# A banded attention and two MLPs on one core: the loads' issue points and the engine that computes the route

## The chip, the cores and the metric
One core of a Trainium2 chip. The metric is device time in microseconds (us) of one execution; lower is better. All arithmetic is fp32 or fp32r.

## What is computed
Attention over 2 batches of 8 heads, 768 tokens, head size 64, with a band and a few global keys, then an MLP with SoLU and a layer norm, then an MLP with a leaky ReLU:
```python
rel = pos[:, None] - pos[None, :]
is_global = pos[None, :] < int(n_global)            # n_global = 8
is_local = (rel >= 0) & (rel < int(n_local))        # n_local = 96
scores = scale * q @ k.T + bias                     # bias = -slope[h] * distance
a = softmax(where(is_global | is_local, scores, -1e9))
x = (a @ v)                                         # 1536 x 512
h = x @ w_in; solu = h * softmax(h)                 # 512 -> 1024
x = (layernorm(solu) * g_ln) @ w_out                # 1024 -> 512
h = x @ w1;  g = max(h, 0) + alpha * min(h, 0)      # 512 -> 2048
out = g @ w2                                        # 2048 -> 512
```
n_local and n_global are inputs of the kernel (`limits`). Where they lie within 97 and 8, the fast path runs; otherwise a general one. With the inputs given here it is the fast one.

## The kernel before
The work of each engine is written out by hand, one block for each engine, with semaphores between them.

**Attention.** The heads are taken in pairs (8 pairs, PAIRS), and each pair in three steps of 256 queries (PER_PAIR = 3), so 24 steps (STEPS). Step m on TensorE (PE) is `scores(m)` (L478, matmuls L500), `values(m - 4)` (L521, L534) and `transposes(m - 2)` (L505, L517), 8, 8 and 16 matmuls in the program, the first two counted twice in the profile. DVE adds the bias and takes the maxima (`maxes`, L1012), ACT the exponentials (L724), DVE the inverse sums (`inverses`: den L1020, inv L1023), POOL multiplies by them (`normalise`, L429), and DVE and ACT carry the transposed probabilities (L1028, L732) and the results (L1039) out of PSUM. In steps 22 and 23 the first up-projections (L575) are woven in. The first steps hold matmuls that only keep PE busy (`keep_busy`, L615); 24 of them are its warm-up ahead of everything.

**The splits.** The MLPs multiply fp32 matrices as a high and a low fp32r part. POOL makes both (`split`: L387 and L390). Which split of w_in follows which normalise is a table, `IN_AT` (L434): after steps 5, 7, 9, 11, 13, 14, 16 and 17; those of the first x follow steps 19 and 20 (`X_AT`). Those of w_out (`split_out`) follow the last normalise and wait also for `vec_in` (gcol, acol).

**The route.** DVE builds the tables of distances (`tables`, L984), in which `limits()` (L904) turns the limits into two numbers, lim (L911). POOL then computes from lim whether they are within reach (`route_of_limits`, L361 to L377: clamp, compare, combine) and sets route_ready. PE (L618), ACT (L796) and DVE (L1052) wait for that, read route into a register (TENSOR_LOAD) and branch. The first scores lie behind that branch. DVE reads it behind the tables and the first bias (L1002).

**The loads.** All of them are issued by SyncE (SP) in program order. Ahead of the loops: the limits, q and k of pair 0 in three pieces (first_in), and q and k of pair 1. `load_qk(u)` (L261) and `load_v(u)` (L269) write into rings of four buffers (DEEP), and wait only for the buffer to be free: for the scores, or the values, of pair u - 4. v is three transfers: 48 rows with what precedes each window, 4 rows of global keys for all six tiles, and 64 rows of the windows themselves. `load_weights` (L281) takes a quarter of w_in or w_out. Otherwise nothing paces SP between `s_done` 1 and the loads of w1, which wait for the last result of the attention (L312). TensorE reads q and k of pair u from step 3u on, ACT copies k's global columns at step 3u - 1 (`glob_keys`, L754), and v of pair u is read at step 3u + 4.

Of the kernel before, what the change touches and what calls it, by code (L numbers as in the profile page):

```python
# [5 lines left out]
def attention_then_two_mlps(nc, q, k, v, limits, w_in, w_out, g_ln, w1, w2, alpha, out):  # L6

    f32, f32r, i32 = mybir.dt.float32, mybir.dt.float32r, mybir.dt.int32
    ALU = mybir.AluOpType
# [3 lines left out]
    P = 128  # L13


    PAIRS, _, S = q.shape
    D = P // 2
    DM = w_in.shape[0]
# [13 lines left out]
    GLOB = 8  # L32
# [4 lines left out]
    LOCAL_MAX = BEFORE[0] + 1  # L37
    STEPS = UNITS // 2
    PER_PAIR = TILES // 2
# [36 lines left out]
    PARTS = 4  # L76
# [10 lines left out]
    with ctx:  # L87
        def small(name, shape, dt=f32):
            return ctx.enter_context(nc.sbuf_tensor(name, shape, dt))

        def sem(name):
            return ctx.enter_context(nc.semaphore(name))
# [3 lines left out]
        lim_high = small("lim_high", [P, 2])  # L96
        lim = small("lim", [P, 2])
        clamped = small("clamped", [P, 2])
        in_reach = small("in_reach", [P, 2])
        route = small("route", [P, 1], i32)  # L100
        g_part_i = small("g_part_i", [P, 1], i32)
        g_part = small("g_part", [P, 1])
# [7 lines left out]
        gcol = small("gcol", [P, K1])  # L110
        acol = small("acol", [P, K2])
# [17 lines left out]
        def at(name, off, shape, dt=f32):  # L129
            return nc.alloc_sbuf_tensor_at(name, shape, dt, offset=base + off)  # L130
# [14 lines left out]
        wi_raw = at("wi_raw", M1 + 16384, [P, KD, F1])  # L145
        wo_raw = at("wo_raw", M1 + 49152, [P, K1, DM])
# [61 lines left out]
        lim_in, vec_in = sem("lim_in"), sem("vec_in")  # L208
# [4 lines left out]
        wi_in, wo_in, w1_in, w2_in = ([sem(f"{w}_in{n}") for n in range(PARTS)] for w in ("wi", "wo", "w1", "w2"))  # L213
        lim_step, route_step, route_ready = sem("lim_step"), sem("route_step"), sem("route_ready")
# [11 lines left out]
        s_done, max_done, exp_done = sem("s_done"), sem("max_done"), sem("exp_done")  # L226
# [16 lines left out]
        def wait(eng, s, value):  # L243

            if value > 0:
                eng.wait_ge(s, value)

        def regions(u):

            return kT[:, u % DEEP, REG:].rearrange("p (r c) -> p r c", c=REG)  # L250
# [8 lines left out]
        @block.sync  # L259
        def _(sp):  # L260
            def load_qk(u):  # L261
                par = u % DEEP

                wait(sp, s_done, PER_PAIR * (u - DEEP + 1))
                sp.dma_start(qT[:, par, :], q[u, :, :]).then_inc(qk_in[par], 16)
                sp.dma_start(regions(u)[:, :, GLOB:REG], k[u, :, :].rearrange("p (t n) -> p t n", n=P))\
                  .then_inc(qk_in[par], 16)

            def load_v(u):  # L269
                par = u % DEEP  # L270

                wait(sp, pv_done, PER_PAIR * (u - DEEP + 1))
                vu = v[u, :, :, :, :]
                r = BEFORE[0] // 2
                sp.dma_start(vw[0:r, par, 1:TILES, :, :], vu[HALF - r:HALF, 0:TILES - 1, :, :])\
                  .then_inc(v_in[par], 16)
                sp.dma_start(vw[r:r + GLOB // 2, par, :, :, :],
                             vu[0:GLOB // 2, 0:1, :, :].to_broadcast([GLOB // 2, TILES, 2, P])).then_inc(v_in[par], 16)
                sp.dma_start(vw[r + GLOB // 2:ROWS, par, :, :, :], vu).then_inc(v_in[par], 16)

            def load_weights(raw, w, arrived, n):  # L281
                kk = raw.shape[1] // PARTS
                sp.dma_start(raw[:, kk * n:kk * (n + 1), :],
                             w[P * kk * n:P * kk * (n + 1), :].rearrange("(k p) n -> p k n", p=P))\
                  .then_inc(arrived[n], 16)

            sp.dma_start(lim_i[:, :], limits).then_inc(lim_in, 16)
            for m in range(PER_PAIR):
                toks = slice(2 * P * m, 2 * P * (m + 1))
                sp.dma_start(qT[:, 0, toks], q[0, :, toks]).then_inc(first_in[m], 16)  # L290

            sp.wait_ge(first_in[0], 32)
            load_qk(1)
            sp.wait_ge(s_done, 1)
            load_v(0)
            load_weights(wi_raw, w_in, wi_in, 0)
            for u in range(1, PAIRS):
                if u + 1 < PAIRS:
                    load_qk(u + 1)
                load_v(u)  # L300
                if u < PARTS:
                    load_weights(wi_raw, w_in, wi_in, u)
            sp.dma_start(gcol[:, :], g_ln).then_inc(vec_in, 16)
            sp.dma_start(acol[:, :], alpha).then_inc(vec_in, 16)
            for n in range(PARTS):
                load_weights(wo_raw, w_out, wo_in, n)

            def load_w1(n):
                sp.dma_start(w1_raw[:, n, :, :],
                             w1[:, QF * n:QF * (n + 1)].rearrange("(k p) n -> p k n", p=P)).then_inc(w1_in[n], 16)  # L310

            sp.wait_ge(x_ready, STEPS)  # L312
            for n in range(QUARTERS - 1):
                load_w1(n)

            sp.wait_ge(h_done, 2 * GROUPS)
            for n in range(PARTS):
                load_weights(w2_raw, w2, w2_in, n)

            sp.wait_ge(tr_done, 4 * GROUPS)  # L320
            load_w1(QUARTERS - 1)
            for g in range(CGROUPS):
                for t in range(CTILES):
                    sp.wait_ge(ostg_ready, CTILES * g + t + 1)
                    sp.dma_start(out[CT * g + P * t:CT * g + P * (t + 1), :], ostg[:, t, :]).then_inc(out_sent[t], 16)
            for n in range(CTILES):
                sp.wait_ge(out_sent[n], 16 * CGROUPS)

        @block.gpsimd
        def _(pool):  # L330
# [27 lines left out]
            nc.gpsimd.iota(rel_i[one, 1, WIN + BEFORE[0] + GLOB:TW], pattern=[[1, HALF]], base=0,  # L358
                           channel_multiplier=0).then_inc(iota_done, 1)

            def route_of_limits():  # L361

                pool.wait_ge(lim_step, 2)
                nc.gpsimd.tensor_scalar(clamped[:, 0:1], lim[:, 0:1], 1.0, float(LOCAL_MAX), ALU.max, ALU.min)
                nc.gpsimd.tensor_scalar(clamped[:, 1:2], lim[:, 1:2], 0.0, float(GLOB), ALU.max, ALU.min)\
                    .then_inc(route_step, 1)
                pool.wait_ge(route_step, 1)
                for n in range(2):
                    last = nc.gpsimd.tensor_scalar(in_reach[:, n:n + 1], clamped[:, n:n + 1], lim[:, n:n + 1], None,
                                                   ALU.is_equal)  # L370
                last.then_inc(route_step, 1)
                pool.wait_ge(route_step, 2)
                nc.gpsimd.tensor_scalar(route[:, :], in_reach[:, 0:1], in_reach[:, 1:2], 1.0,
                                        ALU.mult, ALU.is_lt)\
                    .then_inc(route_ready, 1)

            route_of_limits()  # L377

            pool.wait_ge(bias_made, 1)
            nc.gpsimd.iota(g_key_i[:, :], pattern=[[1, S]], base=0, channel_multiplier=0).then_inc(g_iota_done, 1)  # L380
# [514 lines left out]
        def _(dve):  # L895
# [8 lines left out]
            def limits():  # L904
# [7 lines left out]
                    .then_inc(lim_step, 1)  # L912
                dve.wait_ge(lim_step, 2)

            def general_keys():

                dve.wait_ge(g_iota_done, 2)
                nc.vector.tensor_copy(g_part[:, :], g_part_i[:, :])
                nc.vector.tensor_copy(g_key[:, :], g_key_i[:, :]).then_inc(g_key_step, 1)
                dve.wait_ge(g_key_step, 1)  # L920
                nc.vector.tensor_scalar(g_rel[:, :], g_key[:, :], -1.0, g_part[:, :], ALU.mult, ALU.add)
                nc.vector.tensor_scalar(g_glob[:, :], g_key[:, :], lim[:, 1:2], None, ALU.is_lt)\
                    .then_inc(g_key_step, 1)
                dve.wait_ge(g_key_step, 2)
# [129 lines left out]
            with dve.If(general == 1):  # L1054
                general_keys()
                with dve.Fori(0, B) as b:
                    general_batch(b)
# [159 lines left out]
```

## Time and profile before

| | |
|---|---|
| median of 3 runs | 502.03 us (502.0 to 503.25) |
| the profiled execution's own time | 502.61 us |
| its span | 500.7 us |
| mean granted clock of TensorE | 0.993 |
| busy: PE, DVE, ACT, POOL | 486.8, 261.6, 143.1, 184.3 us |
| chain that ended last, share of PE | 90% |
| moved by DMA | 27.91 MB |

The span is what the profile shows of the program, from its first to its last instruction; the execution's own time has some 2 us around it. A row of the timeline gives the start and length of a group of like instructions, then in brackets how long the engine had been idle before it and what released it; "issue" is idle time in which it waited for nothing that the profile shows. The clock is a share of TensorE's full speed.

### The profile page before, as it was taken

The numbers are of one execution on the slowest core, as the hardware profiler recorded it, in microseconds if no ns is written. First come the engines' busy times: TensorE is split into PE (matmuls) and PEld (weight loads), VectorE is DVE, ScalarE is ACT, GpSimd is POOL, SyncE is SP. The second block draws the span as 40 slices with busy tenths as digits, with TensorE's granted clock in tenths as the row PEclk, the third lists the DMA queues.
The fourth block names the chain that finished last, engine by engine and source line by source line (L and its number), as shares of the span: only waits on it lengthen the run. The fifth ranks groups of instructions, "written<-read, shape, count | busy, mean of one in ns | idle before, by whom it ended". The sixth has DMA issues, their size and how long they took to land.

```text
span 500.7 us, 8553 instructions
## 1 busy us (share of the span) xinstructions
PE 486.8 (97%) x3320; PEld 414.4 (83%) x3320; DVE 261.6 (52%) x686; ACT 143.1 (29%) x363; POOL 184.3 (37%) x261
## 2 busy tenths in 40 slices
PE   6999899999999999999999999999999999999997
PEld 5877677889898989898888888888888888888885
DVE  5988686768584757564344433433433343343341
ACT  3786675342414232332111111121111112111112
POOL 5677786999996020203999400000000000000000
PEclk8999899999999999999999999999999999999999
DMA  5999850060000000082000000020000002000002
GB/s 148 291 259 226 184 171 1 1 253 1 2 1 0 1 2 1 6 329 86 0 1 0 0 2 0 1 84 1 0 0 1 0 2 84 1 0 2 0 0 85
DMA packets 17210, 27.91 MB, mean 56 GB/s; under 512 B 1488, under 2 KB 8208, under 8 KB 17168
## 3 DMA queue, kind: packets, MB, share of 16 engines
q1 hardware_dynamic: 16352, 26.95, 18.6%
q8 instruction: 27, 0.44, 0.4%
q10 hardware_dynamic: 816, 0.39, 0.3%
q14 instruction: 15, 0.12, 0.1%
HBM read 24.20 MB, written 3.15 MB: 55 GB/s over the span
## 4 chain that ended last, share of the span: by engine, by line
PE 90%; DVE 4%; issue 2%; ACT 2%; POOL 1%; POOLq 0%; DVEq 0%; ACTq 0%
PE bank L695 26%; PE bank L677 26%; PE bank L575 12%; PE bank L602 12%; PE bank L534 5%; PE bank L517 5%; PE bank L500 3%; PE bank L587 2%; ACT pr L724 1%; DVE stats L1080 1%; DVE solu L1073 1%; ACT eb L805 0%; DVE b_nmx L1061 0%; DVE lnl L1111 0%; DVE corr L1098 0%
## 5 line engine op out<-in xcount | busy, mean ns | idle before, releaser
L1160 DVE TENSOR_SCALAR gw<-bank,acol 128x512 f32<-128x512 f32 x48 | 36.0, 750 | 158.6 <-PE bank L677 158.6
L876 ACT ACTIVATE gh<-gw 128x512 fp32r<-128x512 f32 x48 | 30.4, 633 | 216.2 <-DVE gw L1162 216.2
L677 PE MATMUL bank<-xh,w1h 128*128 128x512 f32 x192 | 74.9, 390 | 0.0
L677 PE MATMUL bank<-xl,w1h 128*128 128x512 f32 x192 | 74.7, 389 | 0.0
L677 PE MATMUL bank<-xh,w1l 128*128 128x512 f32 x192 | 74.7, 389 | 0.0
L695 PE MATMUL bank<-w2h,gh 128*128 128x512 f32 x192 | 74.7, 389 | 0.0
L695 PE MATMUL bank<-w2l,gh 128*128 128x512 f32 x192 | 74.7, 389 | 0.0
L695 PE MATMUL bank<-w2h,gl 128*128 128x512 f32 x192 | 74.7, 389 | 0.0
L602 PE MATMUL bank<-lnh,woh 128*128 128x256 f32 x192 | 54.4, 283 | 0.1
L602 PE MATMUL bank<-lnl,woh 128*128 128x256 f32 x192 | 54.3, 283 | 0.0
L602 PE MATMUL bank<-lnh,wol 128*128 128x256 f32 x192 | 54.3, 283 | 0.0
L724 ACT ACTIVATE pr<-sb,nmx 128x168 f32<-128x168 f32 x96 | 40.6, 424 | 24.8 <-DVE nmx L1012 23.6
L429 POOL TENSOR_SCALAR pr<-pr,inv 128x168 f32<-128x168 f32 x96 | 38.5, 421 | 22.7 <-DVE inv L1023 22.7
L695 PEld LDWEIGHTS bank<-w2h,gl 128*128 128x128 f32 x192 | 36.1, 188 | 7.5
L695 PEld LDWEIGHTS bank<-w2l,gh 128*128 128x128 f32 x192 | 36.0, 188 | 7.5
L677 PEld LDWEIGHTS bank<-xl,w1h 128*128 128x128 f32 x192 | 36.1, 188 | 7.4
L677 PEld LDWEIGHTS bank<-xh,w1l 128*128 128x128 f32 x192 | 36.0, 188 | 7.5
L695 PEld LDWEIGHTS bank<-w2h,gh 128*128 128x128 f32 x192 | 36.0, 188 | 7.4
L677 PEld LDWEIGHTS bank<-xh,w1h 128*128 128x128 f32 x192 | 36.1, 188 | 7.3
L602 PEld LDWEIGHTS bank<-lnh,woh 128*128 128x128 f32 x192 | 36.8, 192 | 0.7 <-issue 0.5
L602 PEld LDWEIGHTS bank<-lnl,woh 128*128 128x128 f32 x192 | 36.8, 192 | 0.2
L387 POOL CAST xh<-x_or_spare 128x512 fp32r<-128x512 f32 x24 | 15.2, 632 | 59.1 <-ACT x_or_spare L826 59.1
(99 smaller groups left out, 825.1 us busy)
## 6 DMA issues: line engine op xcount, KB each, us to landing
w_raw<-in_moe_w_in SPq DMA_DIRECT2D x4, 1024.0 KB, 6.5
w_raw<-in_moe_w_out SPq DMA_DIRECT2D x4, 1024.0 KB, 9.2
vw<-in_v SPq DMA_DIRECT2D x8, 384.0 KB
out<-ostg SPq DMA_DIRECT2D x12, 256.0 KB, 2.1
qT<-in_q SPq DMA_DIRECT2D x7, 384.0 KB, 12.1
kT<-in_k SPq DMA_DIRECT2D x7, 384.0 KB, 14.3
wi_raw<-in_moe_w_in SPq DMA_DIRECT2D x4, 512.0 KB, 10.6
wo_raw<-in_moe_w_out SPq DMA_DIRECT2D x4, 512.0 KB, 6.5
```

What stands on the lines that cost most here:

```text
L387: nc.gpsimd.tensor_copy(hi, raw).then_inc(whi_done, 1)
L429: last = nc.gpsimd.tensor_scalar(p, p, inv[:, m % 2, 2 * e + j:2 * e + j + 1], 1.0, ALU.mult, ALU.mult)
L500: last = nc.tensor.matmul(sps(m, e, j)[HALF * c:HALF * (c + 1), :], qT[dims, par, P * i + HALF * c:P * i + HALF * (c + 1)], kT[dims, par, ...
L517: last = nc.tensor.transpose(ptps[c][0:n, e, j, h, :], pr[rows, first:first + 2 * n - 1:2], ident[rows, rows])
L534: last = nc.tensor.matmul(ops[m % 2][D * j:D * (j + 1), e, :], vw[0:ROWS, par, i, j, D * h:D * (h + 1)], pT[0:ROWS, m % 2, e, j, h, :], st ...
L575: last = nc.tensor.matmul(hps[t][:, 512 * n:512 * (n + 1)], x, w[:, kk, 512 * n:512 * (n + 1)], start=(kk == 0 and x is hi and w is wih), ...
L602: last = nc.tensor.matmul(x2ps[m // 2][:, GT * n:GT * (n + 1)], w[:, kk, P * m:P * (m + 1)], y[:, kk, :], start=(kk == 0 and w is woh and ...
L677: last = nc.tensor.matmul(gps[n % 4], w[:, q, kk, P * c:P * (c + 1)], x, start=(kk == 0 and w is w1h and x is hi), stop=(kk == KD - 1 and ...
L695: last = nc.tensor.matmul(ops2[t], y[n % GRING][:, P * t:P * (t + 1)], w[:, f, :], start=(f == 0 and y is gh and w is w2h), stop=(f == K2 ...
L724: last = nc.scalar.activation(window(n, j), sb[:, n % RING, j, :], ACT.Exp, bias=nmx[:, n % RING, j:j + 1], scale=-1.0, accum_out=rsum[:, ...
L876: nc.scalar.activation(gh[n % GRING][:, :], gw[:, n % 2, :], ACT.Copy).then_inc(gh_ready, 1)
L1160: nc.vector.tensor_scalar(dst, src, 0.0, acol[:, f:f + 1], ALU.min, ALU.mult).then_inc(gneg_done, 1)
```

## The change
Two edits. SP's loop over pairs becomes a loop over the steps: behind the scores of each step it issues what belongs to it, v of pair u at part 0, q and k of pair u + 2 at part 1, a quarter of w_in at part 2 of the first four pairs (gcol and acol at that of the fifth), and a quarter of w_out with each of the last four steps. And the route is computed by DVE inside `limits()`, ahead of the rest of the tables, in four operations in place of five.
```diff
@@ SP
-            sp.wait_ge(s_done, 1)
-            load_v(0)
-            load_weights(wi_raw, w_in, wi_in, 0)
-            for u in range(1, PAIRS):
-                if u + 1 < PAIRS:
-                    load_qk(u + 1)
-                load_v(u)
-                if u < PARTS:
+
+            for m in range(STEPS):
+                sp.wait_ge(s_done, m + 1)
+                u, part = divmod(m, PER_PAIR)
+                if part == 0:
+                    load_v(u)
+                if part == 1 and u + 2 < PAIRS:
+                    load_qk(u + 2)
+                if part == 2 and u < PARTS:
                     load_weights(wi_raw, w_in, wi_in, u)
-            sp.dma_start(gcol[:, :], g_ln).then_inc(vec_in, 16)
-            sp.dma_start(acol[:, :], alpha).then_inc(vec_in, 16)
-            for n in range(PARTS):
-                load_weights(wo_raw, w_out, wo_in, n)
+                if part == 2 and u == PARTS:
+                    sp.dma_start(gcol[:, :], g_ln).then_inc(vec_in, 16)
+                    sp.dma_start(acol[:, :], alpha).then_inc(vec_in, 16)
+                if m >= STEPS - PARTS:
+                    load_weights(wo_raw, w_out, wo_in, m - STEPS + PARTS)
@@ POOL
-            def route_of_limits():
-
-                pool.wait_ge(lim_step, 2)
-                nc.gpsimd.tensor_scalar(clamped[:, 0:1], lim[:, 0:1], 1.0, float(LOCAL_MAX), ALU.max, ALU.min)
-                nc.gpsimd.tensor_scalar(clamped[:, 1:2], lim[:, 1:2], 0.0, float(GLOB), ALU.max, ALU.min)\
-                    .then_inc(route_step, 1)
...
-                nc.gpsimd.tensor_scalar(route[:, :], in_reach[:, 0:1], in_reach[:, 1:2], 1.0,
-                                        ALU.mult, ALU.is_lt)\
-                    .then_inc(route_ready, 1)
-
-            route_of_limits()
@@ DVE, at the end of limits()
                 dve.wait_ge(lim_step, 2)
+
+                nc.vector.tensor_scalar(clamped[:, 0:1], lim[:, 0:1], 1.0, float(LOCAL_MAX), ALU.max, ALU.min)
+                nc.vector.tensor_scalar(clamped[:, 1:2], lim[:, 1:2], 0.0, float(GLOB), ALU.max, ALU.min)\
+                    .then_inc(route_step, 1)
+                dve.wait_ge(route_step, 1)
+                nc.vector.tensor_tensor(beyond[:, :], clamped[:, :], lim[:, :], ALU.not_equal).then_inc(route_step, 1)
+                dve.wait_ge(route_step, 2)
+                nc.vector.tensor_tensor(route[:, :], beyond[:, 0:1], beyond[:, 1:2], ALU.max).then_inc(route_ready, 1)
```
DVE at the start of the program, in the tables, before the change (far is a mask of the global columns, tab holds distance and mask, L1053 reads the route):
```order
L990 SCALAR_TENSOR_TENSOR tab<-rel_i 128x336
L909 SCALAR_TENSOR_TENSOR lim_high<-lim_i 128x2
L911 SCALAR_TENSOR_TENSOR lim<-lim_high,lim_i 128x2
L992 TENSOR_SCALAR far<-rel_i,lim 128x336
L993 TENSOR_SCALAR tab<-tab,lim 128x336
L994 SCALAR_TENSOR_TENSOR tab<-tab,lim,far 128x336
L1002 SCALAR_TENSOR_TENSOR bias<-tab 128x336 x2
L1053 TENSOR_LOAD route
```
The same place with the change:
```order
L983 SCALAR_TENSOR_TENSOR tab<-rel_i 128x336
L894 SCALAR_TENSOR_TENSOR lim_high<-lim_i 128x2
L896 SCALAR_TENSOR_TENSOR lim<-lim_high,lim_i 128x2
L900 TENSOR_SCALAR clamped<-lim 128x1
L901 TENSOR_SCALAR clamped<-lim 128x1
L904 TENSOR_TENSOR beyond<-clamped,lim 128x2
L906 TENSOR_TENSOR route<-beyond 128x1
L985 TENSOR_SCALAR far<-rel_i,lim 128x336
L986 TENSOR_SCALAR tab<-tab,lim 128x336
L987 SCALAR_TENSOR_TENSOR tab<-tab,lim,far 128x336
L995 SCALAR_TENSOR_TENSOR bias<-tab 128x336 x2
L1046 TENSOR_LOAD route
```
The four operations of the route stand between lim and far; the others keep their order.

SP's queue from the v of pair 0 on, before (vw is v, wi_raw a quarter of w_in; only the first of these rows waits for scores):
```order
L275 DMA vw<-in_v 48x1280
L277 DMA vw<-in_v 4x6x256
L279 DMA vw<-in_v 64x1536
L283 DMA wi_raw<-in_moe_w_in 128x1024
L265 DMA qT<-in_q 128x768
L266 DMA kT<-in_k 128x6x128
L275 DMA vw<-in_v 48x1280
L277 DMA vw<-in_v 4x6x256
L279 DMA vw<-in_v 64x1536
```
The same place with the change; now the first row of v, that of qT and that of wi_raw each wait for the scores of their step:
```order
L275 DMA vw<-in_v 48x1280
L277 DMA vw<-in_v 4x6x256
L279 DMA vw<-in_v 64x1536
L265 DMA qT<-in_q 128x768
L266 DMA kT<-in_k 128x6x128
L283 DMA wi_raw<-in_moe_w_in 128x1024
L275 DMA vw<-in_v 48x1280
L277 DMA vw<-in_v 4x6x256
L279 DMA vw<-in_v 64x1536
```
The quarter of w_in went behind q and k. At the end of the queue the quarters of w_out moved from behind all the loads of attention to among the last v:
```order
-L283 DMA wo_raw<-in_moe_w_out 128x2x512 x4
-L309 DMA w_raw<-in_moe_w_in 128x4x512 x3
+L283 DMA wo_raw<-in_moe_w_out 128x2x512 x3
+L311 DMA w_raw<-in_moe_w_in 128x4x512 x3
```
One of the four stands further up, ahead of the last v; the rows of w1 (here w_raw from in_moe_w_in) differ only in their line.

## Rows read from the trace of the kernel before

**Rows 1.** Page, section 2, 40 slices of the span: TensorE's granted clock, busy share of the DMA engines
```profile
PEclk8999899999999999999999999999999999999999
DMA  5999850060000000082000000020000002000002
```

**Rows 2.** Table by stretches: length, busy us (x instructions) per engine, clock, DMA share, GB/s
```profile
12.00:80.00 68.00, 62.28 (x1007) 50.79 (x1006) 56.86 (x263) 49.60 (x202) 52.07 (x105) 0.97 0.84 210
80.00:200.00 120.00, 119.86 (x849) 107.12 (x848) 79.85 (x216) 40.91 (x74) 75.18 (x81) 1.00 0.08 28
```

**Rows 3.** Timeline of PE, 26 to 80 us: start, length, group [idle before <-releaser]
```profile
28.06 0.33 PE L517 MATMUL bank<-ident,pr 64*84 64x64 f32 x2 [0.20 <-issue]
...
36.47 0.54 PE L534 MATMUL bank<-pT,vw 116*64 116x128 f32 x5 [0.87 <-issue]
...
39.71 1.08 PE L517 MATMUL bank<-ident,pr 64*84 64x64 f32 x16
...
42.48 1.08 PE L517 MATMUL bank<-ident,pr 64*84 64x64 f32 x16
...
44.95 0.58 PE L500 MATMUL bank<-kT,qT 64*64 64x168 f32 x9 [0.94 <-issue]
...
46.48 1.08 PE L517 MATMUL bank<-ident,pr 64*84 64x64 f32 x16
...
52.12 0.43 PE L517 MATMUL bank<-ident,pr 64*84 64x64 f32 x4
54.82 0.87 PE L517 MATMUL bank<-ident,pr 64*84 64x64 f32 x12 [2.27 <-issue]
...
61.28 1.08 PE L517 MATMUL bank<-ident,pr 64*84 64x64 f32 x16
...
79.19 1.08 PE L517 MATMUL bank<-ident,pr 64*84 64x64 f32 x16 [0.60 <-ACT pT L732]
```

**Rows 4.** Table by stretches: between two stops, and behind the last one
```profile
28.06:35.60 7.54, 7.46 (x125) 5.92 (x124) 6.60 (x28) 5.68 (x24) 5.97 (x12) 1.00 1.06 271
56.40:58.30 1.90, 1.90 (x21) 1.57 (x18) 1.41 (x11) 1.12 (x5) 1.41 (x4) 0.50 0.40 129
```

**Rows 5.** Page, section 3, DMA queue with the instructions: packets, MB, share of 16 engines
```profile
q8 instruction: 27, 0.44, 0.4%
```

**Rows 6.** DMA queues in the window 33.6 to 33.8 us, columns as rows 5
```profile
q8 instruction: 1, 0.02, 39.1%
```

**Rows 7.** DMA queues in the window 56.6 to 56.8 us
```profile
q8 instruction: 1, 0.02, 31.3%
```

**Rows 8.** Chain of waits that ended last, 4.6 to 9.1 us: start, length, what
```profile
4.69 0.17 DVE lim L911
...
7.64 1.45 issue
```

**Rows 9.** Timeline of DVE and PE, 6 to 11 us
```profile
6.22 0.93 DVE L1002 SCALAR_TENSOR_TENSOR bias<-tab 128x336 f32<-128x336 f32 x2
...
9.09 2.52 PE L500 MATMUL bank<-kT,qT 64*64 64x168 f32 x32 [2.97 <-issue]
...
10.54 0.33 DVE L1012 CUSTOM_DVE_ANT_0 sb<-bank,bias 128x168 f32<-128x168 f32 x1 [3.39 <-PE bank L500]
```

**Rows 10.** DMA packets and issues, 14 to 56 us: KB each, median us to landing
```profile
DMA packets 7037, 10.68 MB, mean 254 GB/s; under 512 B 457, under 2 KB 5104, under 8 KB 7029
...
kT<-in_k SPq DMA_DIRECT2D x5, 384.0 KB, 14.8
```

**Rows 11.** Timeline of POOL and DVE, 63 to 80 us
```profile
63.56 1.56 POOL L429 TENSOR_SCALAR pr<-pr,inv 128x168 f32<-128x168 f32 x4 [1.30 <-DVE inv L1023]
...
65.75 1.27 POOL L390 TENSOR_TENSOR wil<-wi_raw,wih 128x512 fp32r<-128x512 f32 x1
...
65.85 1.20 DVE L1020 TENSOR_SCALAR den<-rsum 128x5 f32<-128x5 f32 x1
...
79.98 1.56 POOL L429 TENSOR_SCALAR pr<-pr,inv 128x168 f32<-128x168 f32 x4
```

More of the change, by code:

```diff
@@ L98, in attention_then_two_mlps @@
         clamped = small("clamped", [P, 2])
-        in_reach = small("in_reach", [P, 2])
+        beyond = small("beyond", [P, 2])
         route = small("route", [P, 1], i32)
@@ L359, in _ @@
                            channel_multiplier=0).then_inc(iota_done, 1)
-            def route_of_limits():
-                pool.wait_ge(lim_step, 2)
-                nc.gpsimd.tensor_scalar(clamped[:, 0:1], lim[:, 0:1], 1.0, float(LOCAL_MAX), ALU.max, ALU.min)
-                nc.gpsimd.tensor_scalar(clamped[:, 1:2], lim[:, 1:2], 0.0, float(GLOB), ALU.max, ALU.min)\
-                    .then_inc(route_step, 1)
[L367 to L372, printed above, removed]
-                nc.gpsimd.tensor_scalar(route[:, :], in_reach[:, 0:1], in_reach[:, 1:2], 1.0,
-                                        ALU.mult, ALU.is_lt)\
-                    .then_inc(route_ready, 1)
-            route_of_limits()
             pool.wait_ge(bias_made, 1)
```

## The prediction

> **What bounds the kernel now.** I read the page first, for the slices of the span. TensorE (PE) is busy in nine tenths or more of nearly every slice; the granted clock dips twice, in the first slice and in the fifth, and the DMA engines are full in slices 2 to 5 and nearly idle after [rows 1]. A table by stretches says the same in time: from 12 to 80 us PE is busy 62.28 of 68.00 us, from 80 to 200 us 119.86 of 120.00 [rows 2]. So what can be won lies before 80 us; behind it PE is the bound, everything waits for PE, and a shift of the attention stage is passed on unchanged.
>
> The timeline of PE shows where the 5.7 us go. A step (scores of m, values of m-4, transposes of m-2) takes 2.77 us when nothing holds PE: the transposes begin at 39.71 and at 42.48. But PE stops four times in the middle of a group whose operands are all there: before 28.06 (0.20 us), 36.47 (0.87), 44.95 (0.94) and 54.82 (2.27), released by "issue", by nothing that the profile shows [rows 3]. Between two stops it executes the same amount each time: 125 matmuls and 124 weight loads in 7.54 us, with the DMA engines at 1.06 [rows 4]. A constant count of instructions means instruction fetch. One queue carries 27 packets of instructions, 0.44 MB, so 16 KB each [rows 5]. One such packet starts between 33.6 and 33.8 and takes 39.1% of 0.2 us of 16 engines, 1.25 us; it ends near 34.95, and PE resumes 1.5 us later, at 36.47 [rows 3, 6]. PE had resumed from the stop before at 28.06: from there to the packet's start are 5.6 us. After the last stop, when the loads happened to run dry (DMA 0.40 [rows 4]), the same interval is 54.82 to about 56.7, 1.9 us, and the packet takes 1.0 us (31.3%) [rows 7]. So a block is run in about 7.55 us, and its successor needs 5.6 + 1.25 + 1.5 = 8.4 us while the load queue is deep, and 1.9 + 1.0 + 1.6 = 4.5 us while it is empty. The stops are the difference between 8.4 and 7.55. My reading is that the deep queue of loads delays PE's instructions.
>
> The Trainium skill, page "Runtime: NRT & Kernel Launch", section "Instruction fetch mechanics", says that instructions come in blocks of 16 KiB, 256 instructions, and that crossing a boundary is mostly hidden. The block size fits 125 + 124 and a few waits; "mostly hidden" does not fit the stop of 2.27 us. If it did hold here, the second term below would be nothing.
>
> **Part 1: the route on VectorE (DVE).** The last limit is written at 4.86, POOL then takes four small operations, and the chain of waits has 1.45 us of "issue" from 7.64, in which PE reads the route and branches [rows 8]. PE's warm-up had ended at 9.09 - 2.97 = 6.12 [rows 9]. On DVE the four operations are of the kind of lim (0.17 us [rows 8]); with a wait each costs about 0.2 us, so the route is there near 5.5, before the warm-up ends. The gate moves from 7.64 to 6.12: 1.5 us. The first scores then start near 7.6 and, at the same pace as before (9.09 to 10.54), end near 9.0. What the move costs: the tables wait about 0.65 us, the first bias ends near 7.8 in place of 7.15 [rows 9]. DVE then reads the route as well. The trace has no row for that read on DVE; it lies between nothing and the 2.9 us from 7.64 to 10.54. With PE's 1.45 us, the nearest row, DVE is ready near 9.2. I take 1.4 us gained. Ends: DVE's read takes 2.9 us, and 0.2 us is lost; or the clock, no longer left idle for 2.97 us, stays up, the first scores take half as long, and 2.2 us are gained. POOL loses four operations at a time when it only waits for the bias: nothing.
>
> **Part 2: the order and pace of the loads.** The bytes are the same, and the descriptors too (v remains three transfers of 240, 24 and 384 KB). What moves is when SP issues them. Before, SP runs ahead until a buffer is not free, and k lands 14.8 us after its issue at 254 GB/s [rows 10]: that is the queue's depth. After, each step's scores release one batch: v (648 KB), then q and k of the pair after next (768 KB), then a quarter of w_in (512 KB). At 254 GB/s these take 2.6, 3.1 and 2.1 us, 7.8 us in the 8.3 us of three steps. The engines stay some 94% busy up to step 11 and fall to about 70% then, but the backlog never exceeds about one batch, 3 us, and averages 1.4. Four stops are priced from the starts of the transposes [rows 3]: the third is 46.48 - 42.48 - 2.77 = 1.23 us (0.29 over its idle time, for the pipeline to fill); the fourth, with the slow clock behind it (0.50 from 56.40 to 58.30 [rows 4]), is 61.28 - 52.12 - 2 x 2.77 = 3.62; the first two are their idle time and 0.3 each, 0.5 and 1.2. Together 6.5 us. A block is late only if the wait for the packet passes 7.55 - 1.25 - 1.5 = 4.8 us. Between 1.9 (empty) and 5.6 (deep), a backlog of 1.4 to 3 us gives 3 to 5 us. I take 0.4 us of stops left; the ends are nothing and all 6.5.
>
> Where the stops go, **what is late next is POOL**. Its normalise takes 1.56 us a step, a split after it some 1.9 more, with 0.3 us of waiting 3.8 in all. From the normalise at 63.56 to that at 79.98, five steps, four of them with a split, it took 16.42 us where PE wants 13.85; and a den of DVE takes 1.20 us (65.85) as it lies beside POOL's subtraction (65.75, 1.27 us) [rows 11]. PE lost 1.4 us to this already: from 39.71 to 79.19, twelve steps, are 39.48 us, 6.24 over 12 x 2.77, of which the third and fourth stop are 4.85 [rows 3]. Steps 13 and 14, with a split each, stood inside the fourth stop; without it they put POOL behind by 0.9 us, and the alternating splits of steps 5 to 11 by 0.5 (3.8 + 1.9 against 5.54, three or four times). I take 1.2 us given back; ends 0 and 2.5.
>
> Lateness of data: v issued behind scores 3u is read behind scores 3u+4, 11.1 us later; k issued behind scores 3u+1 is read by ACT four steps later as well. With a backlog under 3 us and 3 us of own transfer, they land after 6 to 7 us. I cost this at nothing; the cover is 4 us. w_out is issued with steps 20 to 23, its first use on POOL is behind the last normalise and two splits of x: nothing. wi parts are issued behind steps 2, 5, 8, 11 and split from steps 5, 9, 13, 16: nothing. SP has nothing else queued before w1, which waits for x_ready as before.
>
> **Sum.** Own time of the profiled execution 502.61; 1.4 + (6.5 - 0.4 - 1.2) = 6.3 us less gives 496.3. The median shown is 502.03, 0.6 below that execution, so I predict 495.7.
>
> **The rivals.**
> A, *the fetch doesn't care about depth.* If only whether a load is pending counts, and not how many, then the engines at 94% leave stops 1 to 3 (2.9 us) and half of the fourth (1.8). Gained 1.4 + 1.8, some 0.3 given back: 2.9, so 499.1. Against it: 1.9 against 5.6 us is more than one packet's turn, as a packet of 16 KB itself takes 1.25 us. For it: never did the trace before have a shallow queue that was busy. The Trainium skill speaks for it: "DMA: Bandwidth & Descriptors", section "Queues, rings and completion order", has each engine take turns between its queues packet by packet, by which a deep queue would delay another no more than a shallow one. Chance 0.2.
> B, *no measurable difference.* The stops stay and DVE's late tables eat the start, or POOL, at 3.28 us a step in its crowded stretch [rows 11], gives the rest back: -0.2 + 6.5 - 6.5 = -0.2, so 502.2. Chance 0.08.
> C, *slower: the data come late.* Each k now has about 11 us; before it took 14.8 [rows 10]. If a k still takes that, ACT's copy and then PE wait 3.7 us for each of six pairs, 22 us: 495.7 + 22 = 518. It decides from 11 us on; a lateness of 1.1 us per pair eats the gain. Against it: 14.8 us is time spent behind earlier batches, which aren't there any more. Chance 0.07.
> The forecast as it stands keeps 0.65.
>
> **Range and chances.** The forecast's own terms run from -0.2 to 2.2 and from 2.5 to 6.5 us, so roughly 493.3 to 498. Taking in A gives 493.3 to 500. A measurement here tells about 0.3% (1.5 us) from no change: under 500.5 is faster. The forecast and A lie there: 0.85; same 0.08; slower 0.07.
>
> **What would show it.** Right: PE's first scores near 7.6 us; no PE stop of over 0.5 us by "issue" between 12 and 80 us; landing times of k near 6 us in place of 14.8; the clock at 1.00 from 12 us on; the transposes that began at 79.19 near 73; POOL with hardly a gap from steps 13 to 20. Wrong: stops every 8.4 us as before (A), waits of ACT's kT copy or of PE for DMA (C), or a DVE that reads the route only after 10 us.

## The result, and the profile after

| | before | with the change |
|---|---|---|
| median | 502.1 us (502.0 to 503.25, 4 runs) | 493.4 us (493.35 to 493.41, 4 runs) |
| the profiled execution's own time, span | 502.61, 500.7 us | 493.41, 491.6 us |

The ratio is 0.9821, with a 95% interval of 0.9804 to 0.9839: faster by 8.7 us (1.8%), where 6.3 were forecast. The direction and both places were as predicted; the forecast gain was 2.4 us too small, and 493.4 us lies just inside the lower end of the range, 493.3. Across all the runs shown below, the kernel before gave between 499.8 and 503.8 us; the four runs of the changed one lie within 0.06 us.

The slices of the page, TensorE's clock and the share of the DMA engines, answer to [rows 1]:

```profile
PEclk9999999999999999999999999999999999999999
DMA  6887651330000000461000000020000002000002
```

No dip of the clock is left. The DMA engines are less full in the second to the fifth slice, and have work in the seventh and eighth, which held next to nothing before: the same bytes, later. The table by stretches (length, busy us of PE, PEld, DVE, ACT, POOL, clock, DMA share, GB/s) answers to [rows 2]:

```profile
12.00:80.00 68.00, 66.06 (x1050) 53.98 (x1050) 56.96 (x271) 51.86 (x211) 56.20 (x115) 1.00 0.70 202
80.00:200.00 120.00, 119.85 (x816) 107.67 (x813) 79.55 (x206) 41.27 (x66) 73.87 (x72) 1.00 0.07 27
```

Between 12 and 80 us PE is busy 66.06 us in place of 62.28, and the stretch behind is as full as it was. The timeline of PE (start, length, group, in brackets the idle time before it and what released it) answers to [rows 3, 9]:

```profile
6.96 1.37 PE L485 MATMUL bank<-kT,qT 64*64 64x168 f32 x32 [0.15 <-issue]
...
24.80 1.08 PE L502 MATMUL bank<-ident,pr 64*84 64x64 f32 x16
...
27.56 1.08 PE L502 MATMUL bank<-ident,pr 64*84 64x64 f32 x16
...
33.10 1.08 PE L502 MATMUL bank<-ident,pr 64*84 64x64 f32 x16
...
36.31 1.08 PE L502 MATMUL bank<-ident,pr 64*84 64x64 f32 x16 [0.37 <-issue]
...
39.08 1.08 PE L502 MATMUL bank<-ident,pr 64*84 64x64 f32 x16
...
69.58 1.08 PE L502 MATMUL bank<-ident,pr 64*84 64x64 f32 x16
71.03 0.70 PE L560 MATMUL bank<-wih,xh 128*128 128x512 f32 x2 [0.37 <-POOL xl L375]
```

The first scores begin at 6.96, not at 9.09. The transposes of step 4 begin at 24.80 and from there each step takes 2.77 us but for one, 33.10 to 36.31. Twelve steps, from 36.31 to 69.58, take 33.27 us, which is 12 x 2.77 = 33.24; before, the same twelve took 39.48. None of the four stops is left; the 0.37 us before 36.31 lie ahead of a group and not inside it, and the last wait of the stage is 0.37 us of the first up-projection, for POOL's xl.

The start, in the timeline of DVE, answers to [rows 8, 9]:

```profile
5.34 0.16 DVE L906 TENSOR_TENSOR route<-beyond 128x1 int32<-128x1 f32 x1
...
6.75 0.93 DVE L995 SCALAR_TENSOR_TENSOR bias<-tab 128x336 f32<-128x336 f32 x2
...
8.44 0.33 DVE L1005 CUSTOM_DVE_ANT_0 sb<-bank,bias 128x168 f32<-128x168 f32 x1 [0.77 <-PE bank L485]
```

The route is written at 5.50. PE's first scores follow 1.46 us later; DVE's first maxima stand at 8.44 in place of 10.54, 2.10 us sooner.

DMA packets and issues from 12 to 44 us (KB each, median us from issue to landing) answer to [rows 10]:

```profile
DMA packets 4906, 7.65 MB, mean 239 GB/s; under 512 B 324, under 2 KB 3492, under 8 KB 4899
...
kT<-in_k SPq DMA_DIRECT2D x3, 384.0 KB, 5.3
```

k lands 5.3 us after its issue in place of 14.8: a load no longer waits behind many others.

### The profile page after: what moved, and what is told of

Same layout as the page of the kernel before. It is cut to its first block, busy times and chain, and to the rows that moved or that the text cites. A ratio compares the mean times of both kernels' runs of the same rounds, so it can differ in the third digit from the quotient of the medians.

```text
span 491.6 us, 8561 instructions
## 1 busy us (share of the span) xinstructions
PE 483.9 (98%) x3320; PEld 412.7 (84%) x3320; DVE 259.6 (53%) x690; ACT 142.8 (29%) x363; POOL 181.8 (37%) x256
## 4 chain that ended last, share of the span: by engine, by line
PE 85%; DVE 5%; POOL 5%; ACT 3%; issue 2%; DVEq 0%; ACTq 0%; POOLq 0%
PE bank L680 27%; PE bank L662 26%; PE bank L560 12%; PE bank L587 12%; POOL pr L414 3%; PE bank L519 2%; ACT pr L709 2%; PE bank L502 2%; PE bank L572 2%; PE bank L485 1%; PE bank L600 1%; POOL wil L375 1%; DVE sb L1005 1%; DVE den L1013 1%; DVE stats L1073 1%
```

## The experiments

Two theories were tried against each other. **Depth:** a deep queue of loads delays the blocks of PE's instructions, and the stops are that delay. **A:** any pending load does it. Besides, the two parts of the change were taken apart.

**e1_route_only**: the kernel before with the DVE part alone.
```diff
                 dve.wait_ge(lim_step, 2)
+                nc.vector.tensor_scalar(clamped[:, 0:1], lim[:, 0:1], 1.0, float(LOCAL_MAX), ALU.max, ALU.min)
...
-            route_of_limits()
```


> The kernel before with the route on VectorE alone; the loads as before. Theory (two independent terms: 2.1 us at the start, about 7 us from the stops of TensorE): first scores near 6.96 us as in the changed kernel, first maxima near 8.44, and the stops by issue stay (some 4 us idle between 12 and 80 us), 502.1 - 2.1 = 500.0 us. Rival (the start matters only because it shifts the fetches against the loads): the stops change by more than 1 us in sum, time outside 499.3 to 500.7.

Measured: 497.02 us (495.27 to 500.22, 9 runs), ratio 0.9912 (0.9881 to 0.9943). The start moved as expected, by 2.1 us, but the median fell by 5.0. In its profiled execution (495.36 us) PE shows:

```profile
6.97 1.37 PE L482 MATMUL bank<-kT,qT 64*64 64x168 f32 x32 [0.90 <-issue]
...
26.37 0.32 PE L499 MATMUL bank<-ident,pr 64*84 64x64 f32 x2 [0.57 <-issue]
...
34.58 0.54 PE L516 MATMUL bank<-pT,vw 116*64 116x128 f32 x5 [0.82 <-issue]
```

Two stops are there in the same groups as before, 2 and 5 matmuls ahead of their end, so at the same instruction (compare 28.06 and 36.47 in [rows 3]); the third and the long fourth are not. So the rival held: how the fetches fall against the loads changes with the start, and with it the number and length of the stops, from run to run by 5 us. The two terms are not independent while the queue is deep. That the fall of the fetches against the loads differs in the other executions too is argued from their times; one execution is in the profile.

**e2_loads_only**: the changed kernel with `route_of_limits` back on POOL.
```diff
-                nc.vector.tensor_tensor(route[:, :], beyond[:, 0:1], beyond[:, 1:2], ALU.max).then_inc(route_ready, 1)
+            route_of_limits()
```


> The changed kernel with the route computed by GpSimd as before. Theory: first scores near 9.1 us, no stop by issue over 0.3 us between 12 and 80 us, 493.4 + 2.1 = 495.5 us. Rival (the loads' pace needs the early start): stops come back, over 497 us.

Measured: 496.04 us (495.99 to 496.18), ratio 0.9874 (0.9844 to 0.9903). The first scores, and the longest wait of PE in the attention from 12 us on:

```profile
9.09 2.02 PE L503 MATMUL bank<-kT,qT 64*64 64x168 f32 x32 [2.45 <-issue]
...
49.79 1.08 PE L520 MATMUL bank<-ident,pr 64*84 64x64 f32 x16 [0.42 <-ACT pT L735]
```

No group is interrupted any more: the waits that are left from 12 us on, 0.42 us at most, stand at the start of a group. So the rival fails: the paced loads need no early start, and a start 2.1 us later does not bring the stops back. The loads alone bring 6.0 us and take the spread away; the route brings 2.6 on top of them. It is half a microsecond more than the 2.1 at the start; that half is in the steps of the timeline (one of 3.26 us up to 49.79 which the changed kernel doesn't have), and what causes it is open.

**e3_ahead3**, **e9_ahead1**, **e10_ahead6**: the changed kernel with SP three, one and six steps ahead. Order, bytes and descriptors are the same; what differs is how early each load is issued, and so how deep the queue is. The diff is that of three ahead; the others have 1 and 6 in the place of its last 3.
```diff
-                sp.wait_ge(s_done, m + 1)
+                sp.wait_ge(s_done, max(1, m + 1 - 3))
```


> The changed kernel, but SyncE may issue three steps ahead: one more batch of each kind is in the queue. Same order, same bytes. Depth theory: the backlog goes from about 3 to 8 us and stays, since 7.8 of 8.3 us are needed to drain; the wait for a block of instructions is again 5 us or more, TensorE stops once each 2.7 steps for 0.5 to 1 us up to about 45 us; 495 to 498 us. Rival A (only the order and the pace of the kinds matter, or whether a load is pending, not how many): no stop, 493.4 us.

> The changed kernel with SyncE one step ahead. Depth theory: backlog about 5.5 us at the most in place of 3; the wait for a block of instructions stays under the 4.8 us that a block leaves, or passes it now and then: at most a stop or two of a few tenths, 493.4 to 494.5 us. Rival A: 493.4, as for three ahead, which it has failed.

> The changed kernel with SyncE six steps ahead. Depth theory: the queue is full to the end of the q and k loads as in the kernel before; stops up to beyond 45 us and a longer one possible, 496 to 499 us with a spread of some us. Rival (what delays the instructions saturates at the depth of three ahead): 497.2 as there, with the same spread.

| SP ahead by | k lands after, 12 to 44 us | median (runs) | ratio to before |
|---|---|---|---|
| 0 (the change) | 5.3 us | 493.4 (493.35 to 493.41) | 0.9821 |
| 1 | 8.9 us | 494.28 (494.25 to 495.93) | 0.9846 |
| 3 | 15.3 us | 497.2 (495.28 to 498.39) | 0.9904 |
| 6 | 16.1 us | 498.66 (496.86 to 499.81) | 0.991 |

The landing times, from the DMA issues of 12 to 44 us of one, three and six ahead:

```profile
kT<-in_k SPq DMA_DIRECT2D x4, 384.0 KB, 8.9
```

```profile
kT<-in_k SPq DMA_DIRECT2D x4, 384.0 KB, 15.3
```

```profile
kT<-in_k SPq DMA_DIRECT2D x4, 384.0 KB, 16.1
```

PE's timeline with one ahead:

```profile
26.08 0.32 PE L502 MATMUL bank<-ident,pr 64*84 64x64 f32 x2 [0.31 <-issue]
```

with three ahead:

```profile
24.81 0.97 PE L502 MATMUL bank<-ident,pr 64*84 64x64 f32 x14
26.09 0.32 PE L502 MATMUL bank<-ident,pr 64*84 64x64 f32 x2 [0.30 <-issue]
...
34.40 0.54 PE L519 MATMUL bank<-pT,vw 116*64 116x128 f32 x5 [0.85 <-issue]
```

and with six ahead, with the table by stretches behind the second stop:

```profile
26.76 0.32 PE L502 MATMUL bank<-ident,pr 64*84 64x64 f32 x2 [1.01 <-issue]
...
36.08 0.88 PE L519 MATMUL bank<-pT,vw 116*64 116x128 f32 x5 [1.92 <-issue]
```

```profile
36.00:40.00 4.00, 3.92 (x49) 2.95 (x51) 1.97 (x9) 1.68 (x7) 1.19 (x5) 0.57 1.09 248
```

The stops are back at the same instructions, one of 0.31 us at one ahead; the second is 0.85 us long at three ahead and 1.92 at six, and behind the latter the clock was 0.57 of full speed from 36 to 40 us. Depth is the cause, shown by undoing it alone. Rival A expected no stop and 493.4 us for one and three ahead, and fails. From three to six ahead the landing time hardly grows at first, but the queue stays deep for longer: the one k issued from 44 to 56 us lands after 10.4 us at three ahead and 14.7 at six. Whether six ahead is slower than three is not shown: their runs overlap (495.28 to 498.39 and 496.86 to 499.81), and the rival that the delay saturates stays possible.

The traces also have the packets of instructions, those of the queue of [rows 5]. In windows of 0.2 us, the first from the changed kernel (34.2 to 34.4 us), the second from three ahead (31.4 to 31.6 us):

```profile
q8 instruction: 1, 0.02, 29.2%
```

```profile
q8 instruction: 1, 0.02, 46.5%
```

The table sets the start of such a packet, to 0.1 us, against the moment at which PE last passed the boundary of a block. That moment is the end of the stop; where there is no stop, it is an estimate from the start of the group and the place of the instruction in it.

| kernel | PE passes the boundary | packet starts | delay | PE idle at the next boundary |
|---|---|---|---|---|
| before | 28.06, 36.47, 44.95 | 33.6, 42.1, 51.7 | 5.6, 5.6, 6.8 us | 0.87, 0.94, 2.27 us |
| route only (e1) | 26.37, 34.58 | 31.7, 39.3 | 5.3, 4.7 us | 0.82 us, none |
| six ahead | 26.76, 36.08 | 32.9, 41.8 | 6.1, 5.7 us | 1.92 us, none |
| three ahead | 26.09, 34.40 | 31.4, 38.3 | 5.3, 3.9 us | 0.85 us, none |
| one ahead | 26.08 | 30.3 | 4.2 us | none |
| the change | about 25.7, 32.8, 40.4 | 25.8, 34.3, 43.2 | 0.1, 1.5, 2.8 us | none |

A delay of 5.3 us or more is followed by a stop, one of 4.7 or less is not; the prediction's bound of 4.8 us lies between. The one exception, 5.7 us at six ahead, falls in the stretch with the slow clock, in which PE needs longer for its block. So the time is lost before the packet starts, and a deep queue makes that time longer.

**e5_busy_shallow**: the changed kernel with more to load, so that the engines stay full with a short queue. The added 192 KB pieces are read by nothing.
```diff
+                if part == 2 and u < PARTS:
+                    if u > 0:
+                        sp.wait_ge(fill_in, 16 * u)
+                    sp.dma_start(filler[:, :], w_out[0:P, 0:384]).then_inc(fill_in, 16)
```


> The changed kernel with 192 KB more to load behind steps 2, 5, 8 and 11 (a piece of w_out into memory that nothing reads), so that the loads need 8.5 us of the 8.3 us of three steps: the DMA engines stay full to about 40 us, with never more than one or two batches in the queue. Depth theory: no stop of TensorE over 0.4 us by issue, time 493.4 to 494.2. Rival A (a pending load delays the instructions, however few are pending): stops 1 to 3 come back, 495.3 us or more.

Measured: 493.85 us (493.81 to 493.94), ratio 0.9828 (0.9802 to 0.9853). The table by stretches, and all of PE's waits from 20 to 70 us:

```profile
12.00:44.00 32.00, 30.45 (x516) 25.02 (x516) 29.09 (x138) 26.42 (x109) 25.14 (x54) 1.00 0.96 267
```

```profile
36.28 1.08 PE L509 MATMUL bank<-ident,pr 64*84 64x64 f32 x16 [0.36 <-issue]
...
53.41 1.08 PE L509 MATMUL bank<-ident,pr 64*84 64x64 f32 x16 [0.45 <-issue]
```

The DMA engines are busy 0.96 of the time in place of 0.84, and no group is interrupted: both waits stand at the start of a group of transposes. A packet of instructions starts at 34.2, about 1.4 us after PE passes the boundary at some 32.8, as in the changed kernel. Rival A fails: stops 1 to 3 stay away. The Trainium skill, page "DMA: Bandwidth & Descriptors", section "Queues, rings and completion order", has each engine take turns between its queues packet by packet; by that alone three ahead should have been as fast as none ahead, and it is 3.8 us slower. What in the path holds the packet back until it starts these runs don't show.

**e4_warm16**: the changed kernel with a shorter warm-up.
```diff
-        WARM_UP = 24
+        WARM_UP = 16
```


> The changed kernel with 16 warm-up transposes in place of 24. Theory G (TensorE reads the route while its queued warm-up still runs, so that the gate is route ready at 5.50 plus 1.45): first scores stay near 6.95 us with an idle gap of 1.5 us before them, the first maxima stay near 8.4, time 493.4 within 0.3 us unless the clock drops. Theory W (the read comes behind the warm-up's end and costs 0.15 us): first scores near 5.3 to 5.6 us, maxima bounded by VectorE near 8.4.

Measured: 493.48 us (493.45 to 493.5), ratio 0.9822 (0.9793 to 0.9851).

```profile
1.52 3.68 PE L600 MATMUL bank<-ident 128*128 128x128 f32 x16 [1.52 <-POOL ident L335]
...
6.91 2.52 PE L485 MATMUL bank<-kT,qT 64*64 64x168 f32 x32 [1.72 <-issue]
...
8.44 0.33 DVE L1005 CUSTOM_DVE_ANT_0 sb<-bank,bias 128x168 f32<-128x168 f32 x1 [0.77 <-PE bank L485]
```

The warm-up ends at 5.20, and the first scores still begin at 6.91. They take 2.52 us, as before the change, in place of 1.37, and yet the first maxima stand at 8.44 as with the change: the faster scores are not what the start gains by. Theory G holds: the gate is the route at 5.50 plus 1.45 us, and the sequencer reads it while its queued matmuls still run.

**e6_splits**, **e7_limits_first**, **e8_limits_warm20_splits**: what is left of the two other terms. The first diff is the splits', the second moves the limits.
```diff
-            IN_AT = {5: 0, 7: 1, 9: 2, 11: 3, 13: 4, 14: 5, 16: 6, 17: 7}
-            X_AT = {19: 0, 20: 1}
+            IN_AT = {5: 0, 7: 1, 9: 2, 10: 3, 12: 4, 13: 5, 15: 6, 17: 7}
+            X_AT = {18: 0, 20: 1}
```
```diff
+                limits()
                 dve.wait_ge(iota_done, 4)
                 nc.vector.scalar_tensor_tensor(near, r, -float(2 ** 20), r, ALU.mult, ALU.max)
-                limits()
```


> The changed kernel with the splits spread: after steps 5, 7, 9, 10, 12, 13, 15, 17, those of x after 18 and 20. Theory (GpSimd still costs what its crowded steps push TensorE back, 0.4 us before step 8 and 0.4 us at the first up-projection): the wait of the first up-projection for xl goes, 493.4 - 0.4 to 0.8 = 492.6 to 493.0. Rival (the splits' place costs nothing, or the denominators beside them cost as much wherever they stand): 493.3 to 493.5.

> The changed kernel with the limits and the route ahead of the first table, in the gap in which VectorE waits for GpSimd's iotas. Theory: route ready near 4.3 us in place of 5.5, the first bias ends near 6.95 in place of 7.67; TensorE's first scores stay near 6.95, bounded now by its warm-up (24), the first maxima come near 7.8 in place of 8.44: 493.4 - 0.6 = 492.8. Rival: VectorE's own read of the route, not the bias, holds the maxima and moves less: 493.1 to 493.4.

> Both of the edits before, and a warm-up of 20. Theory: first scores near 6.0 us, first maxima near 7.7, no wait for xl: 493.4 - 0.75 - 0.6 = 492.0. Rival (what is gained at the start is lost again to the splits, since GpSimd is the bound up to step 20): 492.6 to 492.9.

Measured: 493.09 (493.05 to 493.12), ratio 0.9812 (0.9787 to 0.9838); 492.98 (492.94 to 493.36), 0.9813 (0.9787 to 0.9839); both with a warm-up of 20: **492.33** (492.21 to 492.35), 0.9798 (0.9772 to 0.9823). The differences from the change are 0.3, 0.4 and 1.1 us. The intervals of the ratios overlap, and the changed kernel was not timed beside these three, so that the times alone don't show the first two; each has its counterpart in the timeline. The spread splits remove PE's wait of 0.37 us for xl and leave that of 0.36 before step 8, so one of the two waits that its theory named. DVE with the limits first:

```profile
4.03 0.16 DVE L906 TENSOR_TENSOR route<-beyond 128x1 int32<-128x1 f32 x1
...
5.86 0.93 DVE L995 SCALAR_TENSOR_TENSOR bias<-tab 128x336 f32<-128x336 f32 x2
7.56 0.33 DVE L1005 CUSTOM_DVE_ANT_0 sb<-bank,bias 128x168 f32<-128x168 f32 x1 [0.78 <-PE bank L485]
```

The first maxima come 0.88 us sooner, and half of that is lost again at a wait of 0.42 us before the transposes of 52.51, a wait that the last kernel doesn't have. In both kernels the maxima start 0.77 or 0.78 us behind the end of the bias, whatever the pace of PE's scores (e4 too has 8.44). In the program DVE has its own read of the route between the two; that this read holds the maxima is inferred. The last kernel is the fastest of all here; its 492.33 us lie between what its theory (492.0) and its rival (492.6 to 492.9) expected.

## Why the prediction was right, and where it was wrong

Along the profiles: the start gives 2.1 us (10.54 to 8.44). From there to the transposes of step 8 another 1.3 (39.71 to 36.31 is 3.4), the twelve steps 6.2 (39.48 to 33.27), and 0.4 is lost at the first up-projection. Together 9.2 us, as the two profiled executions differ (502.61 to 493.41). In the terms of the prediction:

| term | forecast | from the two profiles |
|---|---|---|
| the start | 1.4 us | 2.1 |
| the four stops | 6.5, less 0.4 left | 6.5, none left |
| given back to POOL | -1.2 | -0.8 (0.44 before 36.31, 0.37 at 71.03) |
| what PE had lost to POOL before | 0, it stays lost | 1.4 won back |
| sum | 6.3 us | 9.2 |

The profiled execution before was 0.5 us above its median, so 8.7 us are left between the medians. The end of the range at 493.3 was the best case of the two terms, 2.2 + 6.5 = 8.7 us. That the measured gain is the same number is luck: it holds 1.4 us that the prediction did not count, and 0.8 that its best case left out. The other end was written as roughly 498, but the same terms at their worst, -0.2 + 2.5 us, give 499.7.

- **What bounds the kernel: right.** All of the gain lies before 80 us, and the stages behind pass it on.
- **The cause of the stops: right.** Same instructions, restored by depth alone, absent with a busy but short queue. That the thing which comes late is a block of PE's instructions is inferred from the constant place of the stops and from the delay of the packets ahead of each of them; the trace doesn't say whose code a packet carries. The Trainium skill's "mostly hidden" (page "Runtime: NRT & Kernel Launch", section "Instruction fetch mechanics") agrees with the trace of the changed kernel, where no stop is left, and not with those of a deep queue, where a stop took up to 1.92 us, or 2.27 in the kernel before.
- **The size of the stops, 6.5 us: right** as a sum for that execution; with it the terms add up to the 9.2 us. 0.4 us were to be left; none was.
- **The step that failed most: what POOL costs.** The prediction let PE keep the 1.4 us that it had lost to POOL before, and give back 1.2 more. PE gave back 0.8 and won the 1.4 back: 0.6 us gained where 1.2 were to be lost, 1.8 of the 2.9 us between 6.3 and 9.2. The timeline of POOL:

```profile
46.98 1.56 POOL L414 TENSOR_SCALAR pr<-pr,inv 128x168 f32<-128x168 f32 x4 [0.37 <-DVE inv L1016]
...
50.46 1.56 POOL L414 TENSOR_SCALAR pr<-pr,inv 128x168 f32<-128x168 f32 x4
...
53.92 3.17 POOL L414 TENSOR_SCALAR pr<-pr,inv 128x168 f32<-128x168 f32 x8
...
58.98 1.55 POOL L414 TENSOR_SCALAR pr<-pr,inv 128x168 f32<-128x168 f32 x4
...
62.42 3.09 POOL L414 TENSOR_SCALAR pr<-pr,inv 128x168 f32<-128x168 f32 x8
...
67.41 1.55 POOL L414 TENSOR_SCALAR pr<-pr,inv 128x168 f32<-128x168 f32 x4
...
70.86 3.09 POOL L414 TENSOR_SCALAR pr<-pr,inv 128x168 f32<-128x168 f32 x8
```

From the normalise of step 13 (46.98) to that of step 21 (the first half of the group at 70.86) some 23.9 us pass, against 22.2 of PE; the prediction's sums come to 25.6. Three things were missed. The 0.35 us of waiting ahead of most normalises vanish once POOL is behind (groups of eight without a gap), so the 16.42 us of [rows 11] were no floor: the same five steps, from the middle of the group at 53.92 to 70.86, take about 15.4 us. And POOL starts ahead: the normalise of step 13 ends at 48.54, its transposes begin at 50.15. This lead of 1.6 us absorbed nearly all of the 1.7 us. What is left is the 0.4 us at 71.03. The third is the den, DVE's sum of the denominators, which takes 0.17 us alone and 1.0 to 1.2 beside POOL's subtraction. Before, this struck twice in the last steps, at 65.85 [rows 11] and here:

```profile
75.20 1.01 DVE L1020 TENSOR_SCALAR den<-rsum 128x5 f32<-128x5 f32 x1 [0.22 <-ACT pr L724]
```

PE lost 1.3 us between the transposes of 66.82 and those of 79.19. In the changed kernel POOL is behind, its subtraction falls elsewhere, and the longest den from 53 to 72 us is this one:

```profile
68.61 0.39 DVE L1013 TENSOR_SCALAR den<-rsum 128x5 f32<-128x5 f32 x1
```

PE loses nothing there. That the shift of POOL is the reason is read from the two timelines; no run tests it by itself. Earlier, before the transposes of 36.31, a den beside a subtraction still costs its 0.44 us:

```profile
32.03 1.27 POOL L375 TENSOR_TENSOR wil<-wi_raw,wih 128x512 fp32r<-128x512 f32 x1
...
32.13 1.20 DVE L1013 TENSOR_SCALAR den<-rsum 128x5 f32<-128x5 f32 x1
```

- **The start, 1.4 us: too small by 0.7.** The step "the gate moves from 7.64 to 6.12" was wrong: I let the read of the route begin at the warm-up's end. It begins when the route is there, under the queued warm-up (e4). So the gate moved by 7.64 - 5.50 = 2.1 us. That DVE would be ready near 9.2 was wrong too: it was ready by 8.44, 0.77 us behind the bias. Its read either begins under the bias or is shorter than PE's 1.45 us; the rows don't tell which. The range's end of 2.2 us had the faster clock as its reason; the scores did run in 1.37 us in place of 2.52, but e4 has the same 8.44 without that.
- **Lateness of data: right.** k in 5.3 us, where 6 to 7 were expected and 11 were free. Rival C did not come up.
- **What I treated as one number was not.** The 6.5 us of stops were read from one execution; e1 shows 5 us between executions with a deep queue. A forecast from one trace of such a kernel carries that uncertainty.

## What to carry to other kernels

When an engine stops in the middle of a group whose operands are ready, count its instructions between two such stops: a constant count points to the fetch of code. Then look at when the packets of instructions start, and try a shorter queue of loads. Issue a load when a step is reached, one step's worth at a time, and look at the time from issue to landing: here 5 us was a queue that did no harm, 9 the edge (one stop of 0.31 us), and 15 or 16 cost 4 to 5 us and made the time vary. Before charging an engine for extra work, subtract its lead over the one that waits for it, and don't count waits that will vanish when it falls behind.

## What the runs showed of the hardware that was not expected

- A register read of the route (1.45 us on PE) runs under matmuls that are already queued; with 16 or 24 of them the first scores begin at 6.91 or 6.96.
- A stop can cost a second time, by the clock: behind a stop of 1.92 us it was 0.57 of full speed from 36 to 40 us, behind one of 2.27 us 0.50 [rows 4], the lower of its two levels; behind the stops of 0.94 us and less in the kernel before it stayed at full speed.
- At the boundaries listed above, packets of instructions start 5.3 to 6.8 us after PE passes them, once 3.9 and once 4.7, while the load queue is deep, and after 0.1 to 2.8 us with a short one, also with the DMA engines busy 0.96 of the time (e5).
- Kernels with a deep load queue vary by 3 to 5 us between executions (495.27 to 500.22 for one of them), those with a short one by 0.05 to 0.4, and the one with SP one step ahead by 1.7.
